# Issuing the gate and val products of a gated layer in turns

### Which function is being tuned?

```python
# x: (4, 4096, 192), weight_gen: (4, 4096, 8, 7)
w = softmax(weight_gen, axis=-1)
conv[b, s, h, g] = sum over k of w[b, s, h, k] * x_pad[b, s + k, h, g]
a = conv.reshape(16384, 192)
gate = 1 / (1 + exp(-(a @ w_gate)))          # w_gate: (192, 1536)
val = a @ w_val                               # w_val: (192, 1536)
out = (gate * val) @ w_out                    # w_out: (1536, 192)
```

### What was edited?

The five terms of gate and the five of val are issued in turns: the first term of gate, the first of val, the second of gate, and so on. Each product still sums in its own bank, in the same order of terms, with the same weights and operands. Gate's semaphore is raised after the ninth matmul of the chunk instead of the fifth, val's after the tenth as before; the wait of val for the sigmoid stands before the second matmul instead of the sixth.

```diff
-                for g, ps, done in ((0, gate_ps(k), gate_done), (1, val_ps(k), val_done)):
-                    if g == 0:
-                        wait(pe, hid_done, s - 1)
-                    else:
-                        wait(pe, sig_done, s)
-                    terms = ((w1_hi[:, 0, g, cols], a_hi[i]), (w1_lo[:, 0, g, cols], a_hi[i]),
-                             (w1_hi[:, 0, g, cols], a_lo[i]), (w1_hi[:, 1, g, cols], a_rem[i]),
-                             (w1_lo[:, 1, g, cols], a_rem[i]))
-                    for n, (w, a) in enumerate(terms):
-                        if isinstance(s, int) and (s, g) == (0, 0) and n in (0, 2, 3):
-
-                            pe.wait_ge(*{0: (a_hi_done, 1), 2: (a_lo_done, 1), 3: (a_lo_done, APARTS)}[n])
-                        mm = pe.matmul(ps[:], w, a[:], start=(n == 0), stop=(n == len(terms) - 1))
-                    mm.then_inc(done, 1)
+                terms = ((w1_hi, 0, a_hi[i]), (w1_lo, 0, a_hi[i]), (w1_hi, 0, a_lo[i]),
+                         (w1_hi, 1, a_rem[i]), (w1_lo, 1, a_rem[i]))
+                for n, (w, part, a) in enumerate(terms):
+                    if isinstance(s, int) and s == 0 and n in (0, 2, 3):
+
+                        pe.wait_ge(*{0: (a_hi_done, 1), 2: (a_lo_done, 1), 3: (a_lo_done, APARTS)}[n])
+                    for g, ps, done in ((0, gate_ps(k), gate_done), (1, val_ps(k), val_done)):
+                        if n == 0 and g == 0:
+                            wait(pe, hid_done, s - 1)
+                        elif n == 0:
+                            wait(pe, sig_done, s)
+                        mm = pe.matmul(ps[:], w[:, part, g, cols], a[:], start=(n == 0), stop=(n == len(terms) - 1))
+                        if n == len(terms) - 1:
+                            mm.then_inc(done, 1)
```

### What does the profiler show before the change?

The page is one execution under the profiler, slowest core; times in us unless marked ns, Lnnn a source line. Parts: engine busy times, 40 slices in busy tenths (PEclk is TensorE's granted clock), DMA queues, the critical chain, the costliest instruction groups (busy, mean ns, idle before and its releaser), DMA issues.

```text
span 1407.9 us, 19738 instructions
## 1 busy us (share of the span) xinstructions
PE 1352.3 (96%) x7104; PEld 1180.4 (84%) x7104; DVE 1000.5 (71%) x1398; ACT 566.5 (40%) x942; POOL 122.6 (9%) x70
## 2 busy tenths in 40 slices
PE   0699999999999999999999999999999999999998
PEld 0588888888888888888888888888888888888887
DVE  3978777767777767776767777776776767777753
ACT  1354444434444443444443344443434443434443
POOL 2613000000000000000000000000000000000000
PEclk9999999999999999999999999999999999999999
DMA  4400111101011010101101011100101101011000
GB/s 130 181 29 12 42 38 39 39 0 67 11 39 39 21 46 11 64 15 39 39 0 67 11 39 39 39 28 11 67 11 39 39 0 67 11 39 39 12 12 12
DMA packets 14047, 52.21 MB, mean 37 GB/s; under 512 B 1497, under 2 KB 5077, under 8 KB 13777
## 3 DMA queue, kind: packets, MB, share of 16 engines
q1 hardware_dynamic: 14032, 52.02, 10.6%
HBM read 39.43 MB, written 12.58 MB: 37 GB/s over the span
## 4 chain that ended last, share of the span: by engine, by line
PE 93%; DVE 2%; DMA 2%; POOL 1%; issue 1%; ACT 1%; SPq 0%; ACTq 0%; DVEq 0%; POOLq 0%
PE up_ps L562 62%; PE y_ps L574 20%; PE y_ps L577 9%; DMA x_in<-in_x_dram 2%; PE turn_ps L539 1%; DVE h_lo L448 1%; PE turn_ps L542 0%; POOL tap_x L192 0%; POOL acc L197 0%; DVE hid L444 0%; DVE w_parts L467 0%; ACT h_hi L327 0%; ACT gen L305 0%; DVE acc L197 0%; DVE top L390 0%
## 5 line engine op out<-in xcount | busy, mean ns | idle before, releaser
L444 DVE TENSOR_TENSOR hid<-up_ps,sig 128x512 f32<-128x512 f32 x384 | 264.9, 690 | 303.3 <-PE up_ps L562 190.1
L574 PE MATMUL y_ps<-w_parts,h_hi 128*128 128x384 f32 x1536 | 462.7, 357 | 3.0 <-DVE h_lo L448 3.0
L327 ACT CAST h_hi<-hid 128x512 fp32r<-128x512 f32 x384 | 238.8, 622 | 496.4 <-DVE hid L444 496.4
L577 PE MATMUL y_ps<-w_parts,h_lo 128*128 128x192 f32 x1536 | 385.5, 251 | 0.0
L322 ACT ACTIVATE sig<-up_ps 128x512 f32<-128x512 f32 x384 | 229.7, 598 | 269.4 <-PE up_ps L562 269.4
L448 DVE TENSOR_TENSOR h_lo<-hid,h_hi 128x512 fp32r<-128x512 f32 x384 | 270.1, 703 | 72.4 <-ACT h_hi L327 69.7
L562 PE MATMUL up_ps<-a_hi,w_hi 128*128 128x512 f32 x768 | 311.5, 406 | 3.0 <-DVE a_rem L435 1.5
L577 PEld LDWEIGHTS y_ps<-w_parts,h_lo 128*128 128x128 f32 x1536 | 292.9, 191 | 13.8
L562 PE MATMUL up_ps<-a_rem,w_hi 128*128 128x512 f32 x768 | 304.4, 396 | 0.0
L574 PEld LDWEIGHTS y_ps<-w_parts,h_hi 128*128 128x128 f32 x1536 | 289.1, 188 | 17.8 <-DVE h_lo L448 3.6
L562 PE MATMUL up_ps<-a_hi,w_lo 128*128 128x512 f32 x768 | 303.3, 395 | 0.0
(11 more groups left out here) (42 smaller groups left out, 332.5 us busy)
## 6 DMA issues: line engine op xcount, KB each, us to landing
x_in<-in_x_dram SPq DMA_DIRECT2D x30, 960.0 KB
out_dram<-y SPq DMA_DIRECT2D x31, 384.0 KB, 2.4
gen<-in_weight_gen_dram SPq DMA_DIRECT2D x1, 1792.0 KB, 13.1
gen<-in_weight_gen_dram SPq DMA_DIRECT2D x1, 1568.0 KB, 9.5
w_raw<-in_moe_w_out_dram SPq DMA_DIRECT2D x1, 1152.0 KB, 15.4
x_in<-in_x_dram SPq DMA_DIRECT2D x1, 768.0 KB
x_in<-in_x_dram SPq DMA_DIRECT2D x4, 139.5 KB
x_in<-in_x_dram SPq DMA_DIRECT2D x1, 384.0 KB
```

The lines of the kernel that those rows point to most:

```text
L327: act.copy(h_hi[k % HB][:], hid[k % 2][:]).then_inc(h_hi_done, 1)
L444: dve.tensor_tensor(hid[k % 2][:], val_ps(k)[:], sig[k % 2][:], ALU.mult).then_inc(hid_done, 1)
L574: pe.matmul(y_ps[:, b, 0:2 * D], h_hi[k % HB][:, cols], w2_parts[:, j].rearrange("p a d -> p (a d)"), start=(j == 0), stop=False, skip_gro ...
L577: mm = pe.matmul(y_ps[:, b, 0:D], h_lo[k % HB][:, cols], w2_parts[:, j, 0], start=False, stop=(j == FC - 1), skip_group_check=True)
```

### How fast was the old version?

| | before |
|---|---|
| time, median of three runs | 1408.25 us (1407.71 to 1408.53) |
| profiled execution, span | 1407.9 us |
| TensorE matmul busy | 1352.3 us (96%) |
| TensorE weight load busy (overlaps) | 1180.4 us (84%) |
| VectorE busy | 1000.5 us (71%) |
| ScalarE busy | 566.5 us (40%) |
| chain that ended last: TensorE / up products | 93% / 62% |

### What was predicted before the run?

TensorE was taken as the bound, busy 300.00 of 300 us. Its work term was zero, pitch was left out as a chance, and waits could cost 1 us: no change, 1408.5 us, range 1385 to 1414 us.

### Faster or slower?

New time over old: 1.0026, so close to no change.

| | before | after |
|---|---|---|
| time, median of nine runs each | 1410.07 us (1407.71 to 1411.21) | 1412.94 us (1411.51 to 1415.63) |
| ratio of the times | 1 | 1.0026, 95% interval 1.0016 to 1.0035 |
| profiled execution, time / span | not listed / 1407.9 us | 1412.06 / 1410.3 us |
| TensorE matmul busy | 1352.3 us | 1352.4 us |
| VectorE busy | 1000.5 us | 989.2 us |

The account below looks back on a forecast made before the run.

Parts of the forecast that it names:

- 1 us for waits: TensorE in the first tile pair, where ScalarE has long exponentials, and the last chunk: may lose tenths, 1 us in all.
- The regular chunk: Sigmoid from about 703.95, hid 0.35 us later; 0.8 us left before the next val product, where 2.6 were; TensorE doesn't wait.
- The pitch: TensorE's matmul spacing: 0.01 us saved per bank change would give 31 us, about 1377 us; counted as chance, not term.
- The strongest way to slower: VectorE late in chunks with two convolution steps, sigmoid misses 0.8 us; 160 chunks lose 0.1 us each: 1424 us; slower 0.16.

Follow-up runs that it names:

- the first four experiments: Kernel after with chunks 22 and 24 put back, 1.0016; kernel before with turns only there, 1.0019; kernel after with chunks 0 to 25 put back, 1.0003; before, sigmoid's signal late, 1.0033.
- the last two: Kernel after with chunks 0 to 10, 22 and 24 in the old order, 1411.00 us, 1.0008; with chunks 8, 22 and 24 so, 1410.40 us, 1.0003.

### Why was the prediction right in the main and short by three microseconds?

The forecast was no change at 1408.5 us, with 1385 to 1414 us as its range. The time was 1412.94 us against 1410.07, ratio 1.0026: inside the range, but slower by a little more than the 0.2% that counted as no change. That it lies inside is in part luck: the prediction allowed 1 us for waits, no term of it led to 1414 us, and the time is 1.1 us below that.

**The main cause.** ScalarE works in order. With the turns gate's semaphore is raised four products later, so in a regular chunk the sigmoid starts 0.93 us later, and TensorE does not wait for it. In the first tile pair (chunks 0 to 23 of 384), however, the sigmoid of chunk 22 stands ahead of a table load and an exponential of 3.20 us, behind which ScalarE still has to copy a part of the input that TensorE needs for chunk 24 (`a_rem`). TensorE was waiting for it already, and the delay goes straight into that wait: 2.36 us instead of 1.46. Then val's first product waits for a sigmoid too, which costs 0.71 us more. With the turns in chunks 22 and 24 alone the kernel took 1411.92 us against 1409.88, ratio 1.0019 (1.0010 to 1.0028). With the old order of products and only the sigmoid's signal late the ratio was 1.0033 (1.0021 to 1.0045). With the turns in all but the first 26 chunks it was 1.0003 (0.9994 to 1.0012).

The rest of the loss lies in the first pair as well, and is less well located. With chunks 22 and 24 back in the old order the ratio was 1.0016 (1.0007 to 1.0025). With chunk 8 back too, whose sigmoid stands ahead of the other long exponential (2.8 us), it was 1.0003 (0.9994 to 1.0012). But with chunks 0 to 10 back beside 22 and 24 it was 1.0008 (0.9999 to 1.0017), and the two profiles that differ in chunk 8 alone differ in the granted clock too. So chunk 8's share stays open. The two parts, 1.0019 and 1.0016, add up to more than the whole 1.0026; their intervals allow for that.

The Trainium skill, page "TensorE: Matmul & The Clock Gate", section "Architectural detail: the array is 16× 32×32, not 1× 128×128", calls ScalarE's queue a strict FIFO. The trace agrees: the copy of `a_rem`, which waited for nothing on TensorE any more, came 0.90 us later with the sigmoid ahead of it.

**The term that was mis-sized.** The prediction said that the first pair and the last chunk may lose some tenths, 1 us in all. The place and the engine were named, the size was not worked out. The exponentials were not put beside TensorE's existing wait for `a_rem`: a wait that is already there has no slack, so the whole 0.90 us of the later sigmoid had to be added. The waits at chunks 22 and 24 came to 1.6 us (0.90 and 0.71) where the clock held, and to 3.2 us where it fell behind them. The last chunk lost 0.3 us, and as much was lost at chunk 19, where TensorE waits for VectorE's convolution (1.76 us instead of 1.42).

**The regular chunk was right.** The prediction put the sigmoid 0.92 us later within the chunk and VectorE's product of gate and val (`hid`) 0.35 us later, with 0.8 us left before val's next product. Measured within the chunk, the sigmoid starts 0.93 us later and `hid` 0.35 us later, and TensorE does not wait: from chunk 23 to chunk 380 the delay stays at 1.97 to 1.98 us.

**The pitch was rightly left out of the sum.** Steps between banks looked 0.01 us shorter than steps within one, which would have saved 31 us. With nine of them per chunk instead of one, a chunk takes 3.45 us where it took 3.44: the difference was the rounding.

**The strongest way to slower was the wrong one.** It laid the loss on VectorE's two convolution steps in 160 chunks, at 0.1 us each. TensorE waited for a sigmoid four times in the whole run, all before 143 us, and with the old order back in the first 26 chunks the ratio was 1.0003.

### What carries over to other kernels?

When a signal is moved later, slack in the steady state is not enough. Look in the prologue for each long instruction that stands behind the signal in an in-order engine, and for each wait of the bounding engine that is already there: such a wait passes on the delay in full. A chunk-by-chunk difference of start times between two traces finds these places at once, and putting the old order back in just those chunks tests them. Compare the granted clock of the two traces at each step of that difference, before a step is put down to the change.

### What did the runs show of the hardware?

- The granted clock behind a wait differs between executions. Before chunk 24 TensorE waited 1.46 us in five profiles (before, and the kernels with chunks 22 and 24 in the old order), and the clock stayed at 1.0 in all of them. It waited 2.36 and then 0.44 us in two: in one the clock stayed at 1.0, in the other it was 0.63 on the mean of 144 to 148 us, at the lower of its two levels (1.2 GHz) for part of it. With a wait of 2.56 us it was 0.60. Where the clock fell behind 2.36 and 0.44 us, the place cost 3.2 us instead of 1.6.
- The length of a wait alone did not tell whether the clock would fall. At the wait ahead of chunk 7's `down` it fell behind 2.53, 2.94 and twice 4.02 us, did not behind 1.78 and 2.82 us, and behind 2.71 us did in one profile and did not in another (0.79 or 1.00 on the mean of 86 to 94 us).
- The scatter between runs goes with the granted clock. Of the 28 runs of the kernel before that stand beside the first four experiments, the eight with a mean granted clock of 0.999 took 1408.1 us on average, and the eleven with 0.995 or 0.996 took 1410.7 us; of the 21 beside the last two, six and seven such runs took 1409.3 and 1410.7 us.
- A fall of the clock in the first tiles was free in one case: at chunk 4 the kernel before was 1.4 us behind the one with chunks 0 to 25 put back, which had no fall there, and at chunk 7 both were level again to 0.1 us, since TensorE then waits for VectorE's convolution rows anyway (2.53 and 4.02 us).
- A switch of ScalarE between sigmoid and exponential cost the table load's 1.28 us and no more: the exponential started 1.29 us after the load did. The Trainium skill, page "ScalarE: Activation LUTs", section "What ACT_TABLE_LOAD costs", gives about 1283 ns for the load, with which the trace agrees, and about 1380 ns of drain beside it, which does not show in these switches; the measurement decides.
